# Units of the recurrence written out, the low halves moved behind the scaling, and the state dropped at each batch's end

## The edit

All periods are written out (and the six units of the second layer), with constant numbers in the waits. On VectorE the slot's low half (h_lo, and x_lo) is taken after the slot's scaling and masked copy. At a batch's last tile the transposes of KT, their copy by ScalarE, the state's products and both updates of U are left out; at a batch's first tile the products with U are left out and U is set by a copy; `keep` is gone. At these tiles the last level scales only one of QT and KT.

```diff
             h = 1 << l
             rows, heads_and_blocks = [2 * H * P, D2], [2 * h, H * (BAND >> l)]
-            return bass.AP(tensor=QK_T[:].tensor, offset=h, ap=[rows, [H * P - h, 2], heads_and_blocks, [1, h]])
-
-        def totals_of_other_half(l):
+            return bass.AP(tensor=QK_T[:].tensor, offset=(h, H * P)[sides[0]],
+                           ap=[rows, [H * P - h, len(sides)], heads_and_blocks, [1, h]])
+
+        def totals_of_other_half(l, sides):
             h, tot = 1 << l, TOT[l]
-            return bass.AP(tensor=tot.tensor, offset=tot.offset,
-                           ap=[list(tot.ap[0]), [1, 2], [2, H * (BAND >> l)], [0, h]])
+            return bass.AP(tensor=tot.tensor, offset=tot.offset + sides[0],
+                           ap=[list(tot.ap[0]), [1, len(sides)], [2, H * (BAND >> l)], [0, h]])
+
+        def sides_needed(g, l):
+
+            if l == LEVELS - 1 and first_of_batch(g):
+                return (1,)
+            if l == LEVELS - 1 and last_of_batch(g):
+                return (0,)
+            return (0, 1)
...
             return [("combine", f - 1)] * (not second and 1 <= f <= NF) + \
                    [("split", f - 1)] * (second and 1 <= f <= NF)
-        def periods(part, loop):
+        def periods(part):
             part(0, attention=True, polar=True, mlp=False, tail=False)
             part(1, attention=True, polar=True, mlp=True, tail=False)
-            part(2, attention=True, polar=True, mlp=True, tail=True)
-            with loop(3, UNITS - 1) as u:
+            for u in range(2, UNITS - 1):
                 part(u, attention=True, polar=True, mlp=True, tail=True)
             part(UNITS - 1, attention=True, polar=False, mlp=True, tail=True)
             part(UNITS, attention=False, polar=False, mlp=True, tail=True)
             part(UNITS + 1, attention=False, polar=False, mlp=False, tail=True)
+
+        def first_of_batch(g):
+            return g % CPB == 0
+
+        def last_of_batch(g):
+            return g % CPB == CPB - 1
+
+        def n_tr(g):
+
+            return (4 * CPB - 1) * (g // CPB) + 4 * (g % CPB) if g >= 0 else -4
+
+        def n_kv(g):
+
+            return (CPB - 1) * (g // CPB) + g % CPB
+
+        def n_state(g):
+
+            return (2 * CPB - 3) * (g // CPB) + max(2 * (g % CPB) - 1, 0)
         def heads(x):
...
                 load_heads(b, j, ((q, QL), (k, KL)), qk_in)
             def load_v(b, j, u):
-                wait_nop(sp, kv_ready, TPU * u)
-                wait_nop(sp, state_done, 5 * u)
+                wait_nop(sp, y_ready, TPU * u)
+                wait_nop(sp, kv_ready, n_kv(TPU * u))
                 for t in range(TPU):
                     t0 = j * UT + t * P
                     sp.dma_start(V[:, t, :, :], v[b, :, t0:t0 + P, :].rearrange("h p d -> p h d")).then_inc(v_in, 16)
-                sp.dma_start(keep[:], c_keep[int(j == UPB - 1), :, :]).then_inc(v_in, 16)
             def load_x(u):
                 wait_nop(sp, y_out, 32 * TPU * (u + 1))
...
                     store_y(u, 1)
                     load_x(u)
                     if left == 0:
-                        wait_nop(sp, kv_ready, TPU * UNITS)
+                        wait_nop(sp, y_ready, TPU * UNITS)
+                        wait_nop(sp, kv_ready, n_kv(TPU * UNITS))
                         sp.dma_start(shared.w2_raw[:, NB2 - 1, :], w3[2 * P:3 * P, :]).then_inc(w2_in, 16)
                         wait_nop(sp, xh_done, UNITS)
                         wait_nop(sp, xl_done, UNITS)
...
                         store_x1(u - 1)
                         store_x1(u)
             batch(0, (1, 2))
-            with sp.Fori(1, B - 1) as b:
+            for b in range(1, B):
                 batch(b, (0, 1, 2))
-            batch(B - 1, (0, 1, 2))
         @block.gpsimd
         def _(pool):
-            nc.gpsimd.memset(U[:], 0.0).then_inc(cleared, 1)
             nc.gpsimd.memset(A[:], 0.0).then_inc(cleared, 1)
             nc.gpsimd.memset(FR[:], 0.0).then_inc(cleared, 1)
...
                     act.wait_ge(lev_ready, LEVELS * (g + 1))
                     nc.scalar.activation(A[0:BAND, :, BAND:P], pL[0:BAND, (LEVELS - 1) % 2, :].rearrange("p (h n) -> p h n", h=H),
                                          ACT.Copy).then_inc(top_copied, 1)
-                    act.wait_ge(tr_ready, 4 * g + 4)
-                    nc.scalar.activation(KS[:].rearrange("p (b h) d -> p b (h d)", b=2),
-                                         pW[:, :, 0:4 * D2], ACT.Copy).then_inc(tr_copied, 1)
+                    if not last_of_batch(g):
+                        act.wait_ge(tr_ready, n_tr(g) + 4)
+                        nc.scalar.activation(KS[:].rearrange("p (b h) d -> p b (h d)", b=2),
+                                             pW[:, :, 0:4 * D2], ACT.Copy).then_inc(tr_copied, 1)
                     act.wait_ge(y_ready, g + 1)
                     wait(act, y_out, 32 * g)
                     nc.scalar.activation(Y[:].rearrange("p n t -> p (n t)"),
...
                     h = 1 << l
                     dve.wait_ge(lev_ready, LEVELS * g + 1 + l)
                     if l == 0:
-                        dve.wait_ge(tr_copied, 4 * g + 3)
+                        dve.wait_ge(tr_copied, n_tr(g) + 3)
                     else:
                         dve.wait_ge(totals, LEVELS * g + l)
                         dve.wait_ge(scaled, LEVELS * g + l)
-                    tt(scaled_halves(l), scaled_halves(l), totals_of_other_half(l), ALU.mult).then_inc(scaled, 1)
+                    qk = scaled_halves(l, sides_needed(g, l))
+                    tt(qk, qk, totals_of_other_half(l, sides_needed(g, l)), ALU.mult).then_inc(scaled, 1)
                     if l < MASKED:
                         dve.wait_ge(diag_done, H * (g + 1))
                         wait(dve, lev_copied, MASKED * g + l)
                             A[:, :, 0:BAND].rearrange("p h (n two x) -> p h n two x", two=2, x=h)[:, :, :, 1, :],
                             masks[:, l, :].rearrange("p (n x) -> p n x", x=h).unsqueeze(1).broadcast_to([P, H, HALF >> l, h]),
                             pL[:, l % 2, 0:H * HALF].rearrange("p (h n x) -> p h n x", h=H, x=h)).then_inc(lev_copied, 1)
-                if stage_no == STATE:
-                    st = 5 * u + 2 * t
+                if stage_no == STATE and not last_of_batch(g):
+                    kv = pW[0:D2, 0, 0:HD].rearrange("p (h d) -> p h d", h=H)
                     dve.wait_ge(y_ready, g + 1)
-                    dve.wait_ge(totals, LEVELS * (g + 1))
-                    tt(U[:], U[:], TOT[LEVELS][:].broadcast_to([D2, H, D]), ALU.mult).then_inc(state_done, 1)
-                    dve.wait_ge(state_done, st + 1)
-                    dve.wait_ge(kv_ready, g + 1)
-                    tt(U[:], U[:], pW[0:D2, 0, 0:HD].rearrange("p (h d) -> p h d", h=H), ALU.add).then_inc(state_done, 1)
-                    if t == TPU - 1:
-                        dve.wait_ge(state_done, st + 2)
-                        ts(U[:], U[:], keep[:], None, ALU.mult).then_inc(state_done, 1)
+                    if first_of_batch(g):
+                        dve.wait_ge(kv_ready, n_kv(g) + 1)
+                        nc.vector.tensor_copy(U[:], kv).then_inc(state_done, 1)
+                    else:
+                        dve.wait_ge(totals, LEVELS * (g + 1))
+                        tt(U[:], U[:], TOT[LEVELS][:].broadcast_to([D2, H, D]), ALU.mult).then_inc(state_done, 1)
+                        dve.wait_ge(state_done, n_state(g) + 1)
+                        dve.wait_ge(kv_ready, n_kv(g) + 1)
+                        tt(U[:], U[:], kv, ALU.add).then_inc(state_done, 1)
             def normalise(u, slot):
                 if slot == 3:
                     dve.wait_ge(newton, 4 * u + 4)
                     for c in range(KC):
                         stt(X[:, c, :], X[:, c, :], gain[:, c:c + 1], R1, ALU.mult, ALU.mult).then_inc(norm, 1)
-            def mlp(u, slot):
-                if slot == PREP - 1:
+            def mlp(u, slot, after):
+                if slot == PREP - 1 and after:
                     dve.wait_ge(xh_done, u + 1)
                     wait(dve, gv_ready, NF * u)
                     tt(x_lo[:], X[:], x_hi[:].bitcast(f32), ALU.subtract).then_inc(xl_done, 1)
                 for step, f in mlp_step("dve", slot):
-                    if step == "combine":
+                    if step == "combine" and not after:
                         dve.wait_ge(silu_done, NF * u + f + 1)
                         wait(dve, hh_done, NF * u + max(f - 1, 0))
                         wait(dve, hl_done, NF * u + max(f - 1, 0))
                         tt(HR[:, f % 2, :], SG[:, f % 2, :], pG[:, f % 2, UT:2 * UT], ALU.mult).then_inc(h_raw, 1)
-                    if step == "split":
+                    if step == "split" and after:
                         dve.wait_ge(hh_done, NF * u + f + 1)
                         wait(dve, out_acc, NF * u + max(f - 1, 0))
```

(89 more changed lines are left out.)

## The program it belongs to

```python
# q, k, v, a_re, a_im: (4, 8, 768, 48); fp32
mag = sqrt(a_re**2 + a_im**2); scale = minimum(mag, 0.999) / (mag + 1e-6)
S_re = S_im = 0                                   # (B, H, D, D)
for t in range(768):
    S_re, S_im = ar*S_re - ai*S_im + outer(k_t, v_t), ar*S_im + ai*S_re
    y[:, :, t] = q_t @ S_re
x = y as (3072 tokens, 384)
x = rmsnorm(x) * g;  x = (silu(x @ w_gate) * (x @ w_val)) @ w_out      # 384 -> 1536 -> 384
out = maximum(x @ w1, x @ w2, x @ w3) @ w_out2                         # 384 -> 768 -> 384
```

## Baseline

| | |
|---|---|
| time, median of 3 (lowest to highest) | 1460.63 us (1460.28 to 1464.58) |
| time of the profiled execution | 1460.01 us |
| its span | 1457.8 us |
| mean granted TensorE clock | 0.963 of full speed |
| TensorE busy | 1304.3 us (89%) |
| VectorE busy | 997.7 us (68%) |
| ScalarE busy | 550.6 us (38%) |
| GpSimd busy | 148.5 us (10%) |

### One profiled run, no edit

How to read it: one execution, slowest core, us unless ns; L and a number is a source line. 1 busy time by engine, 2 the same in 40 slices (tenths; PEclk the granted TensorE clock), 3 DMA queues, 4 the chain that set the end, 5 groups by cost and what they waited for, 6 DMA issues and landing times. The chain is left out here.

```text
span 1457.8 us, 33161 instructions
## 1 busy us (share of the span) xinstructions
PE 1304.3 (89%) x13192; PEld 1184.7 (81%) x13192; DVE 997.7 (68%) x1450; ACT 550.6 (38%) x1014; POOL 148.5 (10%) x211
## 2 busy tenths in 40 slices
PE   0879889998988889898989989889999999999999
PEld 0778778888878888888878878888999888888888
DVE  7697987979789697897969879697646242223222
ACT  2354244454344543444443344543425221222121
POOL 0174310101001010010100101010000000000000
PEclk9999999999999999999999999999999999999999
DMA  3703012120211203012030121201031200110100
GB/s 66 231 13 72 7 23 51 38 52 18 55 20 39 51 18 72 7 34 51 19 71 7 39 45 39 51 18 29 8 125 35 66 12 32 44 43 0 43 22 22
DMA packets 159735, 61.46 MB, mean 42 GB/s; under 512 B 128624, under 2 KB 157680, under 8 KB 159600
## 3 DMA queue, kind: packets, MB, share of 16 engines
q1 hardware_dynamic: 156144, 54.68, 15.1%
q10 hardware_dynamic: 3456, 4.72, 0.9%
HBM read 45.23 MB, written 14.16 MB: 41 GB/s over the span
## 5 line engine op out<-in xcount | busy, mean ns | idle before, releaser
L796 PEld LDWEIGHTS psum<-QK_T 96*64 96x64 f32 x4608 | 152.5, 143 | 103.3 <-DVE QK_T L642 63.8
L796 PE MATMUL psum<-QK_T 96*64 96x32 f32 x4608 | 168.5, 228 | 70.0 <-DVE QK_T L642 69.0
L1044 PE MATMUL psum<-wg_hi,w_hi 128*128 128x512 f32 x648 | 201.5, 393 | 3.2 <-DVE wg_hi L1009 3.2
L1044 PEld LDWEIGHTS psum<-wg_hi,w_hi 128*128 128x128 f32 x648 | 122.8, 190 | 28.8 <-DVE wg_hi L1009 3.4
L1015 DVE TENSOR_TENSOR max<-max,psum 128x512 f32<-128x512 f32 x36 | 24.7, 687 | 177.4 <-ACT max L978 177.4
L849 PE MATMUL psum<-x_hi,wv_hi 128*128 128x256 f32 x432 | 135.9, 315 | 0.0
L849 PE MATMUL psum<-x_hi,wg_hi 128*128 128x256 f32 x432 | 135.4, 313 | 0.3 <-DVE x_lo L693 0.2
L864 PE MATMUL psum<-h_hi,wo_hi 128*128 128x256 f32 x432 | 129.7, 300 | 1.6 <-DVE h_lo L703 1.4
L703 DVE TENSOR_TENSOR h_lo<-HR,h_hi 128x256 fp32r<-128x256 f32 x144 | 69.8, 485 | 84.3 <-ACT h_hi L479 84.3
L1044 PE MATMUL psum<-wg_hi,w_lo 128*128 128x512 f32 x324 | 127.1, 392 | 0.0
L849 PE MATMUL psum<-x_hi,wv_lo 128*128 128x256 f32 x432 | 126.7, 293 | 0.0
(11 more groups left out here) (132 smaller groups left out, 3002.9 us busy)
## 6 DMA issues: line engine op xcount, KB each, us to landing
work<-in_a_re SPq DMA_DIRECT2D x24, 192.0 KB, 3.0
work<-in_a_im SPq DMA_DIRECT2D x24, 192.0 KB, 3.5
work<-in_q SPq DMA_DIRECT2D x24, 192.0 KB, 3.3
work<-in_k SPq DMA_DIRECT2D x24, 192.0 KB, 3.9
work<-in_v SPq DMA_DIRECT2D x24, 192.0 KB, 3.7
y_dram<-Y SPq DMA_DIRECT2D x48, 96.0 KB, 2.1
X<-y_dram SPq DMA_DIRECT2D x12, 384.0 KB, 4.0
x_dram<-X SPq DMA_DIRECT2D x12, 384.0 KB, 2.5
```

Source lines behind the costliest of these rows:

```text
L796: m = mm(pL[cols, l % 2, h * HALF:(h + 1) * HALF].rearrange("p (n x) -> p n x", x=x), KT[:, h, cols], QT[:, h, cols].rearrange("p (n two x ...
L1044: m = mm(pH[:, 3 * (j % 2) + b, :], w, x[:, c, :], start=(n == 0), stop=(n == 3 * KC - 1))
```

## Forecast, written ahead of the run

TensorE was taken to set the pace, busy about nine tenths of the time and losing the rest mostly waiting for VectorE's scaling. Gains of 30 + 25 + 10 = 65 us gave 1396 us, range 1370 to 1425.

## Measured

New time over old: 0.9644, so faster.

The changed kernel takes 1411.5 us, the median of four executions (1399.79 to 1415.37); the kernel before takes 1460.8 us, now also the median of four. The ratio is 0.9644, with a 95% interval of 0.9585 to 0.9703. The profiled execution took 1412.22 us, with a span of 1410.4 us. TensorE is busy for 1271.4 us (before 1304.3), VectorE for 983.5 us (before 997.7).

What follows compares the result with a forecast made beforehand.

Steps and rivals of the forecast that it cites:

- the jumps: Unit loop: each jump back and what follows costs 3.4 to 3.7 us, seven times, so writing out saves 25 us.
- the move: VectorE's scaling put ahead of the low halves: removes about 3 us of TensorE's wait per unit, 30 us over ten units.
- the dropped state: At batch ends, four each of U products, KT transposes and state products disappear: 14 us of TensorE work, counted as 10.
- The clock: Less idling may raise the granted clock; named as a possible help, with no size given.
- what would hold the gain down: VectorE, once its wait for h_hi is gone, gets close to being the limit; no size given.
- The fear that h_lo would come late: Lateness eats the scaling's gain and straight code's fetching costs each unit 3 us or more: about 1470 us; slower 0.03.
- Second layer: After about 1,150 us TensorE stays full, so writing out that layer's loop gains nothing.

## Afterwards

### Why the prediction was right, and where its terms were off

**The measured outcome and its cause.** The kernel went from 1460.8 to 1411.5 us, 49 us faster, because TensorE, which sets the pace of the twelve units, idles less, has less to do, and is granted its full clock for more of the time. Over units 2 to 11 its idle time fell by 17.1 us, from 83.5 to 66.4 us; the waits behind the loop's jumps, 14.7 us before, are gone. Its busy time fell by 27.8 us, from 781.9 to 754.1 us; about 12.8 us of that are dropped work and the other 15 us the same work at a higher clock. No single edit carries the result. Written out alone the kernel took 1444.8 us (16 us less); with the low halves moved as well 1432.6 us (12 us less again); with the state dropped as well 1411.5 us (21 us less again). In the other order the drop gave 17 us and the move 16 us. The kernel that was only written out spread from 1434.6 to 1455.5 us, so the 16, the 12 and the 17 us measured against it are uncertain by some 10 us; the 21 us of the dropped state and the 16 us of the move, each on top of everything else, don't rest on it.

The forecast of 1396 us with a range of 1370 to 1425 us held the time and the direction, but it had 65 us of gain. Its parts were 25 us for the jumps, 30 us for the move and 10 us for the dropped state, against 16, 12 to 16, and 17 to 21 us. That the sum still fell within the range is in part luck: the move was put too high and the dropped state too low. The clock was named as a thing that might help, without a number, and it is 15 of the 45 us over units 2 to 11.

**The jump of the loop: the price was right, the sum was given back in part.** It was read as 3.4 to 3.7 us from the difference between the first pass of the loop and the seven after it. With two units in each pass, and so four jumps less, the kernel took 1445.9 us, 3.7 us less for each jump. TensorE's idle time behind a jump fell with it, from 14.7 us in seven waits to 6.8 us in three. The Trainium skill gives a cause for such a loss, in "Runtime: NRT & Kernel Launch", section "Instruction fetch mechanics": prefetch is sequential, and a taken branch to code that isn't held has to fetch it before the engine goes on. The trace agrees that time is lost behind the jump, though it doesn't show the fetch.

What the forecast missed is that the units without a jump don't always run at the 85 us that unit 2 had shown. With the loops written out and nothing else, executions took 1434.6 us at a granted clock of 0.965 and 1455.5 us at 0.946. Against the kernel before, the profiled one of 1451.6 us idled for 19.4 us less over units 2 to 11, but was busy for 12.9 us more with the same instructions. Its unit 2 took 84.9 us at a clock of 0.96 and its unit 6 88.7 us at 0.90. Both had a wait of 2.1 us for the scaling in front of the stretch at half clock; behind it that stretch lasted for 3 us in one and for at least 9 us in the other, and the long one came back in five units in a row. Why one unit gets the short stretch and another the long one isn't shown. The Trainium skill, "TensorE: Matmul & The Clock Gate", section "Part 1: The HAM clock gate (the "warmup" mystery)", says that the default state of the clock is throttled and that activity releases it, and that the count of slow matmuls varies from run to run of one kernel. The trace agrees with both levels and with the variation.

**The low halves behind the scaling: the wait went, half of its price came.** It was argued that the scaling stands behind VectorE's wait for ScalarE's h_hi, and that moving it ahead takes away half to two thirds of TensorE's wait, 3 us per unit. The wait that this argument meant did go: in each of units 2 to 10 TensorE had waited 2.1 us in front of the second level and no longer does. But 0.8 us came back in front of the third level, and the sum of the waits for the scaling only went from 72.4 to 68.0 us over the units; the part of it in front of the last level rose from 17.8 to 21.1 us. The step that was mis-sized is the share of the wait that goes away. In a unit's first tile VectorE has work without a pause from shortly behind the first scaling to the end of the ladder (in unit 2 for 26 us), so a scaling that starts earlier is soon held by the reciprocals and products between the levels. With the four small reciprocals of a unit (1.35 us each) replaced by cheap multiplications the kernel took 1381.0 us, 30.5 us less than the changed one, and the wait in front of the last level fell to 11.8 us. The forecast named VectorE as what would hold the gain down, but gave it no number.

Nor is the 12 to 16 us that the move gave all idle time, as the forecast counted it. With the loops written out and the state carried on, the profiled executions idled for 64.1 us over units 2 to 11 without the move and for 68.4 us with it; what fell was the busy time, from 794.8 to 772.1 us, at a clock of 0.93 and then 0.96. With the state dropped the idle time did fall, from 77.3 to 66.4 us, and the busy time by another 8.0 us. So the move pays in both ways, and how much in each depends on the clock. The fear that h_lo would come late is not borne out: between 170 and 1050 us no matmul of the changed kernel waits for it, and one weight load for 0.3 us.

**The batch ends: too little was credited.** The 14 us of dropped TensorE work was counted as 10 us, on the argument that VectorE and ScalarE share that stretch. The whole of it came through, and some more: dropping the state on top of the other two edits took TensorE's busy time over units 2 to 11 from 772.1 to 754.1 us (18.0 us, 12.8 of them dropped work) and its idle time from 68.4 to 66.4 us. Two of the three units without any batch end became shorter as well: units 4 and 7, with the same work, took 82.3 us in the changed kernel and 85.3 us in the same kernel with the state carried on, while unit 10 took 85.1 and 85.3 us. That is not the `keep` multiplication: with a like one put back after each unit the kernel took 1413.7 us and unit 4 again 82.27 us. What goes with the length of such a unit is the granted clock, 0.98 against 0.96. The kernel with the state carried on had a unit of 82.5 us too, its unit 2, and its clock there was 0.98, so the short length doesn't need the drop. That shorter batch-end units shift the pattern of the clock is the reading that is left; no run here set the pattern by itself, so it is argued and not shown.

**Second layer.** That it would gain nothing held: TensorE was busy for 300.2 of 305 us before and 299.2 of 305 us after.

### What to carry to other kernels

In a kernel with a long loop body, compare the first pass of the loop with the later ones: the difference is an estimate of the price of the jump, here 3.4 to 3.7 us, and a run with fewer jumps tests it. Putting two units into a pass won 14.6 us where writing out everything won 15.7 us at the median. When a wait is moved off one engine's path, add up what that engine still has to do before the next hand-over; if it has no pause left there, only the pause that went is won. Where TensorE's granted clock differs from unit to unit, price a part by the whole unit's length at each clock level seen, and repeat the run, since identical units differed here by over 4% (84.9 and 88.7 us).

### What was not expected of the hardware

The same written-out unit took 84.9 or 88.7 us, with VectorE busy for 73.2 or 73.6 us, according to the granted clock (0.96 or 0.90), and the pattern locked in: units 5 to 9 took 88.73, 88.73, 88.74, 88.72 and 88.71 us. With the low halves moved, the units locked in at 85.3 us (0.96) after two of 82.5 and 83.9 us (0.98). In the runs made together on one chip, the kernel before spread over 8.2 us in seven executions (1455.4 to 1463.6) and the one that was only written out over 21.0 us in four.
